# Overflow lists of a mixture of experts: GpSimd record stores against one-hot products on TensorE

**Profiler page.** The page is one execution under the profiler, slowest core; times in us unless marked ns, Lnnn a source line. Parts: engine busy times, 40 slices in busy tenths (PEclk is TensorE's granted clock), DMA queues, the critical chain, the costliest instruction groups (busy, mean ns, idle before and its releaser), DMA issues.

```text
span 819.5 us, 18889 instructions
## 1 busy us (share of the span) xinstructions
PE 678.9 (83%) x7224; PEld 639.2 (78%) x7224; DVE 645.0 (79%) x1227; ACT 492.9 (60%) x705; POOL 277.6 (34%) x235
## 2 busy tenths in 40 slices
PE   0525252199999999849999999999999999999996
PEld 0313231188888888748999999999999999999995
DVE  7999999999999999777767667756887675657661
ACT  7698988566667665444565555545654554555550
POOL 3200000011111111037686566533324237865322
PEclk9866665599999999959999999999999999999999
DMA  7222220038733333186666665566665565556620
GB/s 188 60 71 68 63 72 0 0 74 168 154 115 114 97 100 111 48 216 235 199 215 217 217 223 200 200 194 203 231 224 186 187 239 194 184 188 229 242 93 29
DMA packets 80219, 123.97 MB, mean 151 GB/s; under 512 B 14826, under 2 KB 62454, under 8 KB 79968
## 3 DMA queue, kind: packets, MB, share of 16 engines
q1 hardware_dynamic: 71392, 106.48, 42.4%
q0 software_dynamic: 8768, 16.72, 5.9%
HBM read 111.35 MB, written 13.84 MB: 153 GB/s over the span
## 4 chain that ended last, share of the span: by engine, by line
PE 51%; issue 2%; DMA 2%; DVE 1%; ACT 1%; POOLq 0%; SPq 0%; POOL 0%; DVEq 0%; ACTq 0%
PE banks L1303 23%; PE banks L1286 22%; PE banks L1268 2%; PE banks L1261 2%; DMA raw<-w2a 2%; PE banks L1271 1%; PE banks L1252 1%; DVE w_lo L895 0%; ACT w_hi L884 0%; SPq L867 0%; POOLq L1211 0%; POOL out L1182 0%; POOLq L1006 0%; DVE mix_hT_lo L1583 0%; DVE mix_xT_lo L1592 0%
## 5 line engine op out<-in xcount | busy, mean ns | idle before, releaser
L1286 PE MATMUL banks<-mix_xT_hi,w_hi 128*128 128x240 f32 x576 | 162.6, 282 | 2.4 <-issue 1.9
L1303 PE MATMUL banks<-mix_hT_hi,w_hi 128*128 128x240 f32 x576 | 163.2, 283 | 0.3 <-DVE w_lo L895 0.3
L1286 PE MATMUL banks<-mix_xT_lo,w_hi 128*128 128x240 f32 x576 | 158.8, 276 | 0.5 <-issue 0.3
L1303 PE MATMUL banks<-mix_hT_lo,w_hi 128*128 128x240 f32 x576 | 158.7, 276 | 0.0
L1286 PE MATMUL banks<-mix_xT_hi,w_lo 128*128 128x240 f32 x576 | 158.3, 275 | 0.1
L1303 PE MATMUL banks<-mix_hT_hi,w_lo 128*128 128x240 f32 x576 | 158.2, 275 | 0.0
L699 PE MATMUL banks<-sq,ident 128*128 128x288 f32 x104 | 47.2, 634 | 82.2 <-ACT sq L616 82.2
L1286 PEld LDWEIGHTS banks<-mix_xT_hi,w_hi 128*128 128x128 f32 x576 | 109.1, 189 | 3.3 <-issue 3.3
L1286 PEld LDWEIGHTS banks<-mix_xT_hi,w_lo 128*128 128x128 f32 x576 | 109.3, 190 | 0.7 <-issue 0.7
L1303 PEld LDWEIGHTS banks<-mix_hT_hi,w_hi 128*128 128x128 f32 x576 | 109.3, 190 | 0.6 <-DVE w_lo L895 0.5
L1303 PEld LDWEIGHTS banks<-mix_hT_lo,w_hi 128*128 128x128 f32 x576 | 109.3, 190 | 0.0
(11 more groups left out here) (225 smaller groups left out, 1512.5 us busy)
## 6 DMA issues: line engine op xcount, KB each, us to landing
raw<-w1b SPq DMA_DIRECT2D x16, 1536.0 KB
raw<-w2b SPq DMA_DIRECT2D x16, 1536.0 KB
raw<-w1a SPq DMA_DIRECT2D x8, 1536.0 KB
raw<-w2a SPq DMA_DIRECT2D x8, 1536.0 KB
ring<-a SPq DMA_DIRECT2D x9, 864.0 KB, 4.9
qk<-q SPq DMA_DIRECT2D x48, 96.0 KB, 2.2
qk<-k SPq DMA_DIRECT2D x48, 96.0 KB, 2.2
vt<-v SPq DMA_DIRECT2D x24, 192.0 KB, 2.5
```

What stands on the lines that cost most here:

```text
L1286: last = pe.matmul(pU[g % TURNS][:, n * N:(n + 1) * N], w1p[m][:, b, c, f * P:(f + 1) * P], xT[s][:, c, 0:N], start=(c == 0 and (s, m) == ...
L1303: last = pe.matmul(turned(c)[:, 0:N], w2p[m][:, b, f, c * P:(c + 1) * P], hT[s][:, f, 0:N], start=(f == 0 and c % 2 == 0 and (s, m) == PAS ...
```

**Starting point.**

- profiled execution, its own time: 821.29 us
- its span in the trace: 819.5 us
- TensorE products busy: 678.9 us (83%)
- VectorE busy: 645.0 us (79%)
- ScalarE busy: 492.9 us (60%)
- GpSimd busy: 277.6 us (34%)
- granted clock of TensorE, 348 to 369 us, then 369 to 817 us: 0.59, 1.00
- first expert product starts: 368.90 us
- VectorE's overflow work in the head: 369.11 to 372.95 us

**Reference program.**

```python
def _moe_ref(x, w_skip, w_gate, w1, w2):          # 3072 tokens, D 384, 8 experts, F 1024
    out = x.copy()
    do_compute = (x @ w_skip) > 0
    xc = x[do_compute]
    logits = xc @ w_gate
    e_idx = np.argmax(logits, axis=1)             # gate_w: softmax at the expert chosen
    for e in range(E):
        mask = e_idx == e
        h = np.maximum(xc[mask] @ w1[e], 0.0)
        y[mask] = gate_w[mask, None] * (h @ w2[e])
    out[do_compute] = xc + y
    return out

def _moe2_ref(x, expert_emb, tau, w1, w2):        # the same on all tokens,
    logits = xn @ en.T / tau                      # x and embeddings normalised, no x added
    ...

def reference(**kwargs):
    attn_out = _attn_ref(**attn_kwargs)           # a linear recurrence, 4 x 8 heads, 768 steps
    x = attn_out as (3072, 384) tokens
    x = _moe_ref(x=x, **moe_kwargs)
    return _moe2_ref(x=x, **moe2_kwargs)
```

**Patch.** The overflow records are no longer stored by GpSimd. Both tables in DRAM, their clearing, the 24 indirect stores of phases 0 and 2 and the loads back are taken out. VectorE makes for each token its overflow list column (`over_columns`), a one-hot over the 24 columns and five entries from it (`over_entries`), and TensorE multiplies them by `spot` (`list_over`, 24 products of 120 columns for each phase, between expert products in slots (0, 2) and (1, 7)); `over_index` takes them from PSUM. `spot` now holds the token's place within its slot of 240, so `place` works that out for phases 0 and 2. `entry` is laid out by unit, with its 80 columns adjacent.

```diff
-        entry = sbuf("entry", [P, 5 * LOW, UNITS], BF16)
+        entry = sbuf("entry", [P, UNITS, 5 * LOW], BF16)
+        hot = sbuf("hot", [P, SUB * MOST, UNITS], BF16)
+        over_entry = sbuf("over_entry", [P, UNITS, 5 * SUB * MOST], BF16)
         spot = sbuf("spot", [P, UNITS, P], BF16)
...
-
-            def store_overflow(ph, units):
-                pool.wait_ge(ph.table_cleared, 16)
-                pool.wait_ge(ph.positions_ready, 1)
-                pool.sem_inc(pool_carrier, 1)
-                for u in units:
-                    pool.indirect_dma_start(ph.table.rearrange("p (c e) -> (p c) e", e=2),
-                                            bass.IndirectOffsetOnAxis(ap=position[:, u:u + 1], axis=0),
-                                            record[:, u, :], None,
-                                            bounds_check=ph.OVER * SUB * P - 1, oob_is_err=False
-                                            ).then_inc(ph.overflow_stored, 16)
 
...
-                    pool.wait_ge(ph.overflow_loaded, 16)
+                    pool.wait_ge(ph.over_ready, 2)
                     pool.sem_inc(pool_carrier, 1)
-                if ph.n == 0 and slot.at in STORED:
-                    store_overflow(ph, range(*STORED[slot.at]))
-                if (ph.n, slot.at) == (1, 7):
-                    store_overflow(phases[2], range(0, 8))
-                if (ph.n, slot.at) in ((2, 0), (2, 1)):
-                    store_overflow(ph, range(slot.at * 8 + 8, slot.at * 8 + 16))
-                if (ph.n, slot.at) in ((0, 3), (2, 2)):
-                    pool.wait_ge(ph.overflow_stored, 16 * UNITS)
-                    pool.sem_inc(pool_carrier, 1)
-                    pool.dma_start(ph.lists[:, E:, :, :].rearrange("p j s e -> p (j s e)"), ph.table
-                                   ).then_inc(ph.overflow_loaded, 16)
...
-                                     entry[:, low * LOW:high * LOW, u],
+                                     entry[:, u, low * LOW:high * LOW],
                                      start=(u == 0), stop=(u == UNITS - 1))
                 if units[-1] == UNITS - 1:
                     last.then_inc(done, 1)
+
+            def list_over(ph, units):
+                n = 5 * SUB * ph.OVER
+                pe.wait_ge(ph.over_entered, 1)
+                for u in units:
+                    last = pe.matmul(pL[:, LATE:LATE + n], spot[:, u, :], over_entry[:, u, 0:n],
+                                     start=(u == 0), stop=(u == UNITS - 1))
+                if units[-1] == UNITS - 1:
+                    last.then_inc(ph.over_listed, 1)
...
+                        if (ph.n, slot.at) == (0, 2):
+                            list_over(ph, units)
+                        if (ph.n, slot.at) == (1, 7):
+                            list_over(phases[2], units)
...
-                done(dve.tensor_scalar(fold[:, :], rank[:, :], float(P), -float(P), ALU.is_ge, ALU.mult))
-                dve.tensor_tensor(inside[:, :], fold[:, :], rank[:, :], ALU.add).then_inc(step, 1)
+                if ph.dynamic:
+                    whole, within = part[:, 0], part[:, 1]
+                    done(dve.tensor_scalar(whole, rank[:, :], 1.0 / ph.CAP, -0.5 + 0.5 / ph.CAP, ALU.mult, ALU.add))
+                    done(dve.tensor_scalar(whole, whole, ROUND, None, ALU.add))
+                    done(dve.tensor_scalar(whole, whole, -ROUND, None, ALU.add))
+                    done(dve.scalar_tensor_tensor(within, whole, -float(ph.CAP), rank[:, :], ALU.mult, ALU.add))
+                else:
+                    within = rank[:, :]
+                done(dve.tensor_scalar(fold[:, :], within, float(P), -float(P), ALU.is_ge, ALU.mult))
+                dve.tensor_tensor(inside[:, :], fold[:, :], within, ALU.add).then_inc(step, 1)
                 count[0] += 1
-                dve.tensor_scalar(entry[:, 0:LOW, :], by_column(reach), part_no[:, :], None, ALU.mult)
-                done(dve.tensor_tensor(entry[:, LOW:2 * LOW, :], by_column(reach), by_unit(token_hi[:, :]), ALU.mult))
+                dve.tensor_scalar(entries(0), by_column(reach), part_no[:, :], None, ALU.mult)
+                done(dve.tensor_tensor(entries(1), by_column(reach), by_unit(token_hi[:, :]), ALU.mult))
+
+            def entries(n):
+                return entry[:, :, n * LOW:(n + 1) * LOW].rearrange("p u c -> p c u")
 
             def by_column(a):
...
                 for n in range(3):
-                    last = dve.tensor_tensor(entry[:, (2 + n) * LOW:(3 + n) * LOW, :], by_column(reach),
+                    last = dve.tensor_tensor(entries(2 + n), by_column(reach),
                                              by_unit(values[:, n]), ALU.mult)
...
-            def overflow_places(ph):
-                if ph.n > 0:
-                    dve.wait_ge(phases[0].overflow_stored, 16 * UNITS)
+                done(dve.tensor_reduce(begin[:, :], starts[:, :, :].rearrange("p e u -> p u e"), AX_X, ALU.add))
+
+            def over_columns(ph):
                 whole, within, gone = (part[:, k] for k in range(3))
-                wide = float(ph.OVER * SUB)
-                done(dve.tensor_scalar(whole, rank[:, :], 1.0 / ph.CAP, -0.5 + 0.5 / ph.CAP, ALU.mult, ALU.add))
-                done(dve.tensor_scalar(whole, whole, ROUND, None, ALU.add))
-                done(dve.tensor_scalar(whole, whole, -ROUND, None, ALU.add))
                 dve.tensor_tensor(begin[:, :], begin[:, :], whole, ALU.add).then_inc(step, 1)
                 count[0] += 1
-                done(dve.scalar_tensor_tensor(within, whole, -float(ph.CAP), rank[:, :], ALU.mult, ALU.add))
-                done(dve.tensor_scalar(gone, within, float(P), 1.0 - P * wide, ALU.is_ge, ALU.mult))
-                done(dve.scalar_tensor_tensor(within, within, wide, gone, ALU.mult, ALU.add))
-                done(dve.tensor_scalar(gone, whole, 0.5, 131072.0, ALU.is_lt, ALU.mult))
-                done(dve.scalar_tensor_tensor(within, begin[:, :], float(SUB), within, ALU.mult, ALU.add))
-                dve.tensor_copy(record[:, :, :].bitcast(F32)[:, :, 1], weight[:, :])
-                dve.scalar_tensor_tensor(position[:, :], within, -float(SUB), gone, ALU.add, ALU.add
-                                         ).then_inc(ph.positions_ready, 1)
+                done(dve.tensor_scalar(gone, whole, 0.5, 4096.0, ALU.is_lt, ALU.mult))
+                done(dve.scalar_tensor_tensor(gone, within, float(P), gone, ALU.is_ge, ALU.add))
+                done(dve.tensor_scalar(gone, gone, -float(SUB), None, ALU.add))
+                dve.scalar_tensor_tensor(column[:, :], begin[:, :], float(SUB), gone, ALU.mult, ALU.add
+                                         ).then_inc(step, 1)
+                count[0] += 1
+
+            def over_entries(ph):
+                n = SUB * ph.OVER
+                one = hot[:, 0:n, :]
+
+                def late(k):
+                    return over_entry[:, :, k * n:(k + 1) * n].rearrange("p u c -> p c u")
+
+                def each(a):
+                    return a.unsqueeze(1).to_broadcast([P, n, UNITS])
+
+                dve.wait_ge(step, count[0])
+                done(dve.tensor_tensor(one, iota[:, 0:n].unsqueeze(2).to_broadcast([P, n, UNITS]), each(column[:, :]),
+                                       ALU.is_equal))
+                dve.tensor_scalar(late(0), one, part_no[:, :], None, ALU.mult)
+                dve.tensor_tensor(late(1), one, each(token_hi[:, :]), ALU.mult)
+                for k in range(3):
+                    last = dve.tensor_tensor(late(2 + k), one, each(values[:, k]), ALU.mult)
+                last.then_inc(ph.over_entered, 1)
+
+            def over_index(ph):
+                n = SUB * ph.OVER
+                dve.wait_ge(ph.over_listed, 1)
+                done(dve.tensor_reduce(over_found[:, 0:n],
+                                       pL[:, LATE:LATE + 2 * n].rearrange("p (a c) -> p c a", a=2), AX_X, ALU.add))
+                dve.tensor_scalar(ph.idx[:, E:, :], over_found[:, 0:n].rearrange("p (o s) -> p o s", s=SUB), float(PAD),
+                                  None, ALU.add).then_inc(ph.over_ready, 1)
+                dve.tensor_reduce(ph.gate[:, E:, :],
+                                  pL[:, LATE + 2 * n:LATE + 5 * n].rearrange("p (a o s) -> p o s a", a=3, s=SUB),
+                                  AX_X, ALU.add).then_inc(ph.over_ready, 1)
...
+                if at == (0, 0):
+                    overflow_slots(ph)
+                    over_columns(ph)
+                if at == (0, 1):
+                    over_entries(ph)
...
                     remain(phases[1])
+                    over_index(ph)
...
                 if at == (1, 6):
                     overflow_slots(phases[2])
+                    over_columns(phases[2])
+                    over_entries(phases[2])
                 if at == (1, 7):
-                    overflow_places(phases[2])
+                    over_index(phases[2])
                 if slot.at == "loop" and slot.b == 1:
```

(29 more changed lines are left out.)

**After the run.** Slower: a run takes 3.3% more time than it did.

The changed kernel takes 851.97 us (median of 10 runs, 849.19 to 855.27) beside 824.15 us for the kernel before on the same chips: a ratio of 1.0333, with a 95% interval of 1.0303 to 1.0363. It is slower by some 28 us. The ratio is of fast runs alone, since two of the ten runs of the kernel before took 988.24 and 2514.66 us. The forecast was 824.0 us, 819.5 to 829.0.

The account below looks back on a forecast made before the run. TensorE was taken to set the time from the first expert product on. Products +1.6 us, head +1.2, hidden split -0.9 and VectorE's entries +0.5 made +2.4 us, less about 1: 824.0 us, range 819.5 to 829.0.

Parts of the forecast that it names:

- Five writes of entries across units: In the head on VectorE: five writes of entries go across units, some 0.15 us more each.
- The head: Start of the kernel, where TensorE waits for VectorE: the experts were to start 1.2 us later.
- the four new small operations: In the head, four small VectorE operations now ahead of the spots: 1.0 us, by three of them in 0.77 us.
- Six new operations of 576 values: VectorE's new entries, about 4 us, twice: fit in its gaps but may hold up phase 1's last slot, +0.5 us.
- VectorE's overflow work left the place ahead of the first hidden split: The first hidden split would then wait only for ScalarE: -0.9 us.
- a weight load and waits in the first slots: In the first slots, which come earlier: about 1 us taken off the sum.
- The forecast's own way to slower: New products at 1.5 ns a column cost 9 us, with 5 us VectorE backlog in slots (0,1), (1,7): 838 us.
- The products on TensorE: 48 added products of 120 adjacent columns, 0.06 us each: 2.9 us, with eight breaks 3.7 us.
- Six list products of 80 columns: List products on TensorE: 0.12 us each at 48 bytes apart, 0.06 us adjacent; 1.5 us given back for 24.
- GpSimd's stores and the tables in DRAM give nothing directly: Stores, tables and their DMAs lie beside TensorE's work; taking them out gives nothing directly.

**Why the prediction was wrong.**

**The main cause.** The kernel became 28 us slower because VectorE now writes its 2-byte list entries 160 and 240 bytes apart, which made those operations some 3.5 to 6.5 times as long, and TensorE had to wait for them and then ran for a while at its lower clock. With the whole change kept, and only the order of VectorE's walk turned so that each result is written beside the last, the kernel took 824.4 us, the same as before the change (ratio 0.9996, interval 0.9971 to 1.0022).

**Five writes of entries across units, taken at some 0.15 us more each: the step that failed.** With that a product of 384 values would have taken some 0.5 us. It went from 0.35 to 1.97 us; measured alone it is 0.36 us in order and 1.76 us at 160 bytes. The head became 5.8 us longer where 1.2 us were forecast: the two writes ahead of the spots took 2.0 us more and the three of the gate values 4.1 us more, the four new small operations 0.85 us, and the list products behind them gave 1.1 us back. By the Trainium skill (Vector Engine (DVE) Microarchitecture Reference, section 5.2) a destination that hops at every 4-byte element costs 1.71 to 2.51 ns per column. The trace agrees for 4-byte results: 0.90 us for 384 values, 2.3 ns each. 2-byte results, measured at 1.76 us, are 4.6 ns each.

**Six new operations of 576 values, taken at about 4 us in VectorE's gaps, with +0.5 us for the whole.** The same error in size: they were 12.1 us in slot (0,1) and 11.8 us between slots (1,6) and (1,7). They no longer fit in the gaps. In the second set of experts VectorE was busy 117.78 of 170 us before, which leaves some 5 us free in a slot of 17.5 us, and it works in order, so the split of the next slot's input in the one case, and the first hidden split of slot (1,7) in the other, came after them. TensorE stood still for 6.1 and 10.1 us. With the list entries back in their old layout and only the overflow entries scattered, the kernel took 843.56 us and both stalls were there, so the overflow entries make about 20 of the 28 us. Written in order, the same six operations in the same places leave single waits of 1.6 and 1.8 us.

**No term for the clock.** Behind each stall TensorE ran at a granted 0.50 to 0.54, its 1.2 GHz level, for 10 and 4 us: 52 and 18 products, 0.10 us more for most of them, about 5 and 1.8 us. Together with the waits and 1.2 us of new products (four groups of six at 0.30 us) that is 12.3 and 13.1 us of the 12.4 and 13.4 us by which the kernel falls back at the two places. The forecast priced a stall at its own length only.

**What was given back early: less than forecast.** VectorE's overflow work left the place ahead of the first hidden split, which was to give 0.9 us; from its first expert product to the next slot's transposes TensorE took 11.8 us before and 11.6 us after. Another 1 us was to come off by a weight load and waits in the first slots; the wait ahead of the second slot was 1.4 us before and 1.2 us after.

**The forecast's own way to slower, 838 us.** It had the right mechanism, a VectorE backlog in slots (0,1) and (1,7), but gave it 5 us and let TensorE's products carry 9 us. The products were not dear: 48 at 0.05 us are 2.4 us.

**The products on TensorE: right.** The forecast was 0.06 us for one of 120 adjacent columns; measured are 0.05 us. Six list products of 80 columns fell from 0.74 to 0.21 us where a fall to half was forecast. That distance does cost TensorE something: with both tables laid by column, the 120-column products took 0.18 us each and the kernel 831.43 us.

**GpSimd's stores and the tables in DRAM give nothing directly: right.** GpSimd's busy time fell from 277.6 us to 213.5 us in the kernel that writes in order, and the time of that kernel is that of the kernel before.

**What to carry to other kernels.**

When a layout is turned for one engine, price the other end of it too: turn the writer's walk with the layout, so that results are written in order and the distance falls on its read. Here that is worth 28 us against the scattered writes, and it keeps TensorE's cheaper reads; the whole change then costs nothing and gains nothing. Before new work is called "in the gaps" of an engine that works in order, compare its length in one piece with the free time of that one slot and name the next instruction that another engine waits for; if it is too long, it costs the wait and then the clock.

**What the runs showed of the hardware.**

- VectorE's two-source product of 384 2-byte values: 0.36 us with results in order, 0.58 us at 4 bytes, 1.01 us at 8 bytes, 1.76 us at 160 bytes. So it rises already at the first few bytes of distance. What 4-byte results take in order was not measured, and why 2-byte results cost twice the 4-byte ones (1.76 and 0.90 us) was not tried.
- With one source and a scalar the same scattered write takes 1.03 us (0.32 us in order), so the scattered product of two sources is the dearer one, though the order in which the source is read changes nothing. Why is open.
- In the kernel the scattered products of 384 values show a mean duration of 1.97 us beside 1.76 us alone, but there they overlap: three in a row took 5.02 us, 1.67 us each. They are no dearer than alone.
- TensorE reading its moving columns 48 bytes apart takes 0.18 us for 120 columns, 0.05 us with adjacent ones.
